# Before the first expansion: one written order per engine, a first half in pieces, and weight low parts taken by TensorE

## What was changed

- The plans repeated per stage are replaced by one list per engine, written out from the first piece to the last. SP, PE, DVE and ACT each walk their list in order; the last number of a piece is the half it belongs to. "up", "d0"/"d12", "g", "lo" and "hi" are the pieces of a slot.
- In half 0 the gates are loaded, squared, rooted and normalised in three groups of blocks (5, 5 and 6). The other halves are normalised whole.
- The lanes of a block are laid out chunk by chunk. The prefix is applied, the powers are squared and (in half 0) inverted per chunk; query and key products have separate pieces and semaphores, and so have their stores.
- The first dense layer's low parts are no longer VectorE's. TensorE multiplies the staged weights by the identity and the high part by the negated identity into one PSUM bank, and ScalarE copies the difference out as the low part. The six banks that are used are those of the expansion and its accumulators.
- Chunk 1 has transposed keys and queries in spare tiles of their own.
- At the point where VectorE takes the last low part of x of half 0, the old plans had run half 1 up to the first chunk's query and key products, and half 2 up to its scaling; the new list has run half 1 up to block 13 and nothing of half 2.

```diff
-GROUPS = [(0, 6), (6, 12), (12, 16)]
+CL = KT * CB
+
+GROUPS = [(0, 5), (5, 10), (10, BLK)]
+NG = len(GROUPS)
...
+SP_ORDER = [
+    ("a", 0, 1, 0), ("a", 1, 2, 0), ("a", 2, 3, 0), ("k", 0), ("q", 0, 0), ("v", 1, 0), ("v", 0, 0), ("a", 0, 3,
+    1), ("w", 0, 1, 0), ("w", 1, 2, 0), ("w", 2, 3, 0), ("w", 3, 4, 0), ("w", 4, 5, 0), ("w", 5, 6, 0), ("w", 6,
+    7, 0), ("w", 7, 8, 0), ("w", 8, 9, 0), ("w", 9, 10, 0), ("w", 10, 11, 0), ("q", 1, 0), ("store_q", 0, 0),
+    ("qT", 0, 0), ("store_q", 1, 0), ("q", 2, 0), ("store_k", 0, 0), ("qT", 1, 0), ("kT", 0, 0), ("w", 11, 12, 0),
...
-PE_PLAN = [
-    ["d0", "d12", "up"],
-    ["d0", "d12", ("kt", 0, 1), "up", ("a", 0, 0, 1), ("a", 0, 1, 1)],
-    ["d0", "d12", "up"],
-    [("y", 0, 1), ("st", 0, 1), "d0", "d12", "up"],
-    ["d0", "d12", ("kt", 1, 1), "up", ("a", 1, 0, 1)],
...
+PE_ORDER = [
+    ("cut", 0, 1, 0), ("cut", 1, 2, 0), ("cut", 2, 3, 0), ("cut", 3, 4, 0), ("cut", 4, 5, 0), ("cut", 5, 6, 0),
+    ("cut", 6, 7, 0), ("cut", 7, 8, 0), ("cut", 8, 9, 0), ("cut", 9, 10, 0), ("cut", 10, 11, 0), ("kt", 0, 0),
+    ("a", 0, 0, 0), ("a", 0, 1, 0), ("y", 0, 0), ("st", 0, 0), ("kt", 1, 0), ("cut", 11, 12, 0), ("a", 1, 0, 0),
+    ("a", 1, 1, 0), ("cut", 12, 13, 0), ("y", 1, 0), ("st", 1, 0), ("cut", 13, 14, 0), ("kt", 2, 0), ("a", 2, 0,
+    0), ("a", 2, 1, 0), ("y", 2, 0), ("st", 2, 0), ("cut", 14, 15, 0), ("cut", 15, 16, 0), "up", "up", "up", "d0",
+    "d12", "up", "d0", "d12", "up", "d0", "d12", "up", "d0", "d12", "up", "d0", "d12", "up", "d0", "d12", ("kt",
+    0, 1), "up", ("a", 0, 0, 1), ("a", 0, 1, 1), "d0", "d12", "up", ("y", 0, 1), ("st", 0, 1), "d0", "d12", ("kt",
...
-DVE_PLAN = [
-    ["lo", "g", ("block", 4, 2), ("mask", 0, 0, 1), ("mask", 0, 1, 1)],
-    ["lo", "g"],
-    [("block", 5, 2), ("qk", 2, 1), "lo", "g", ("block", 6, 2), ("state", 0, 1), ("block", 7, 2)],
-    [("block", 8, 2), "lo", ("block", 9, 2), "g", ("block", 10, 2), ("block", 11, 2), ("block", 12, 2)],
...
+DVE_ORDER = [
+    ("power_in", 0, 1, 0), ("power_in", 1, 2, 0), ("scale", 0, 0, 1, 0), ("scale", 1, 0, 1, 0), ("power_in", 2, 3,
+    0), ("scale", 2, 0, 1, 0), ("normalise", 0, 1, 0), ("scale", 0, 1, 2, 0), ("scale", 1, 1, 2, 0), ("block", 1,
+    0), ("block", 2, 0), ("block", 3, 0), ("block", 4, 0), ("scale", 0, 2, 3, 0), ("scale", 2, 1, 2, 0), ("scale",
+    1, 2, 3, 0), ("normalise", 1, 2, 0), ("scale", 2, 2, 3, 0), ("block", 5, 0), ("block", 6, 0), ("block", 7, 0),
+    ("block", 8, 0), ("block", 9, 0), ("normalise", 2, 3, 0), ("block", 10, 0), ("block", 11, 0), ("block", 12,
+    0), ("block", 13, 0), ("block", 14, 0), ("block", 15, 0), ("totals", 0), ("level", 0, 0), ("level", 1, 0),
+    ("level", 2, 0), ("level", 3, 0), ("level", 4, 0), ("apply", 0, 0), ("q", 0, 0), ("power", 0, 1, 0), ("apply",
+    1, 0), ("invert", 0, 0, 1, 0), ("invert", 1, 0, 1, 0), ("q", 1, 0), ("power", 1, 2, 0), ("kk", 0, 1, 0), ("k",
+    0, 0), ("invert", 0, 1, 2, 0), ("invert", 1, 1, 2, 0), ("kk", 1, 2, 0), ("apply", 2, 0), ("k", 1, 0), ("q", 2,
+    0), ("power", 2, 3, 0), ("power_in", 0, 3, 1), ("invert", 0, 2, 3, 0), ("invert", 1, 2, 3, 0), ("kk", 2, 3,
+    0), ("k", 2, 0), ("mask", 0, 0, 0), ("mask", 0, 1, 0), ("state", 0, 0), ("scale", 0, 0, 3, 1), ("scale", 1, 0,
+    3, 1), ("mask", 1, 0, 0), ("mask", 1, 1, 0), ("scale", 2, 0, 3, 1), ("xlo", 0, 0), ("normalise", 0, 3, 1),
+    ("state", 1, 0), ("carry", 1), ("block", 1, 1), ("block", 2, 1), ("block", 3, 1), ("mask", 2, 0, 0), ("mask",
+    2, 1, 0), ("xlo", 1, 0), ("block", 4, 1), ("block", 5, 1), ("block", 6, 1), ("block", 7, 1), ("state", 2, 0),
+    ("block", 8, 1), ("block", 9, 1), ("block", 10, 1), ("block", 11, 1), ("block", 12, 1), ("block", 13, 1),
+    ("xlo", 2, 0), ("block", 14, 1), ("block", 15, 1), ("totals", 1), ("level", 0, 1), ("level", 1, 1), "g",
...
+ACT_ORDER = [
+    ("squares", 0, 1, 0), ("squares", 1, 2, 0), ("root", 0, 1, 0), ("inverse", 0, 1, 0), ("squares", 2, 3, 0),
+    ("root", 1, 2, 0), ("root", 2, 3, 0), ("set", 0), ("inverse", 1, 2, 0), ("inverse", 2, 3, 0), ("nim", 0, 1,
+    0), ("w_hi", 0, 1, 0), ("w_hi", 1, 2, 0), ("w_hi", 2, 3, 0), ("w_lo", 0, 1, 0), ("w_lo", 1, 2, 0), ("nim", 1,
+    2, 0), ("w_lo", 2, 3, 0), ("w_hi", 3, 4, 0), ("w_hi", 4, 5, 0), ("w_lo", 3, 4, 0), ("nim", 2, 3, 0),
+    ("squares", 0, 3, 1), ("w_lo", 4, 5, 0), ("w_hi", 5, 6, 0), ("w_hi", 6, 7, 0), ("w_lo", 5, 6, 0), ("w_hi", 7,
+    8, 0), ("w_lo", 6, 7, 0), ("w_lo", 7, 8, 0), ("pow", 0, 1, 0), ("w_hi", 8, 9, 0), ("pow_inverse", 0, 1, 0),
+    ("pow", 1, 2, 0), ("w_hi", 9, 10, 0), ("w_lo", 8, 9, 0), ("pow_inverse", 1, 2, 0), ("w_hi", 10, 11, 0),
+    ("w_lo", 9, 10, 0), ("pow", 2, 3, 0), ("w_lo", 10, 11, 0), ("pow_inverse", 2, 3, 0), ("kt", 0, 0), ("root", 0,
+    3, 1), ("set", 0), ("inverse", 0, 3, 1), ("y", 0, 0), ("w_hi", 11, 12, 0), ("kt", 1, 0), ("w_hi", 12, 13, 0),
+    ("w_hi", 13, 14, 0), ("w_lo", 11, 12, 0), ("xhi", 0, 0), ("y", 1, 0), ("nim", 0, 3, 1), ("w_lo", 12, 13, 0),
+    ("kt", 2, 0), ("xhi", 1, 0), ("w_lo", 13, 14, 0), ("y", 2, 0), ("w_hi", 14, 15, 0), ("w_hi", 15, 16, 0),
+    ("w_lo", 14, 15, 0), ("xhi", 2, 0), ("w_lo", 15, 16, 0), ("a_load", 2), "up", "up", "hi", "up", ("squares", 0,
+    3, 2), "hi", "up", ("pow", 0, 2, 1), "hi", "up", ("pow", 2, 3, 1), ("pow_inverse", 0, 3, 1), "hi", ("root", 0,
...
+        cut_banks = acc + up
+        cut_mm = sem("cut_mm")
+        def halves(n):
+            parts = []
+            for src, hi, lo in moe_parts(w_in, w_out, wi, wo):
+                parts += [(hi[:, c:c + GT], lo[:, c:c + GT]) for c in range(0, src.shape[1], GT)]
+            return [(stage[:, n % 3, j * GT:(j + 1) * GT], *parts[2 * n + j], cut_banks[2 * (n % 3) + j])
+                    for j in range(2)]
+        def pe_cut(pe, first, end):
+            for n in range(first, end):
+                pe.wait_ge(w_hi_done, n + 1)
+                wait(pe, w_cut, n - 2)
+                for w, hi, _, bank in halves(n):
+                    nc.tensor.matmul(bank[:, :], ident[:, :], w, start=True, stop=False)
+                    nc.tensor.matmul(bank[:, :], minus[:, :], hi, start=False, stop=True).then_inc(cut_mm, 1)
+        def act_cut_lo(act, first, end):
+            for n in range(first, end):
+                act.wait_ge(cut_mm, 2 * n + 2)
+                for _, _, lo, bank in halves(n):
+                    last = nc.scalar.activation(lo, bank[:, :], ACT.Copy)
+                last.then_inc(w_cut, 1)
...
+        def keys(n):
+            return spare[0] if n == 1 else kT[:, :, :]
+
+        def queries(n):
+            return spare[1] if n == 1 else qT[:, :, :]
...
+        def act_squares(act, h, first, end):
+            if h == 0:
+                act.wait_ge(a_first[first], 16)
+            else:
+                act.wait_ge(a_loaded[h % 2], 16 * ((h + 1) // 2))
+            wait(act, normalised, NG * h)
+            cols = norm_cols(first, end)
+            nc.scalar.activation(wrk[:, :, cols], big[:, rows_of(h % 2), cols], ACT.Square)\
+              .then_inc(squared, end - first)
+
...
+        def dve_apply(dve, h, c):
+            at = scan_from(h) + K_APPLY + 3 * c
+            re, im = [chunk_lanes(big[:, row[h % 2], :], c, c + 1) for row in (RE, IM)]
+            run = pre[:, :, c * CB:(c + 1) * CB, :].rearrange("p r b k -> p r (b k)")
+            parts = prd.rearrange("p (j c a) -> p c j a", c=NCH, a=CL)
+            rest = parts[:, 2]
+            dims = [list(d) for d in rest.ap]
+            apart = bass.AP(tensor=rest.tensor, offset=rest.offset,
+                            ap=[dims[0], [im.offset - rest.offset, 2]] + dims[1:])
+            both = pair(big, h % 2).rearrange("p c (j a) -> p c j a", a=LANES)[:, :, :, c * CL:(c + 1) * CL]
             dve.wait_ge(scan_link, at)
-            for f, rows in enumerate((RE[h % 2], IM[h % 2])):
-                nc.vector.tensor_tensor(lanes(view[f]), lanes(wide(big[:, rows, cols], 1, 2)),
-                                        wide(pre[:, 1 - f:3 - f, :], 2, end - first), ALU.mult).then_inc(scan_link, 1)
+            nc.vector.tensor_tensor(parts[:, 0:2], wide(re, 1, 2), wide(run[:, 1:3], 2, BLK), ALU.mult)\
+              .then_inc(scan_link, 1)
+            nc.vector.tensor_tensor(apart, wide(im, 1, 2), wide(run[:, 0:2], 2, BLK), ALU.mult).then_inc(scan_link, 1)
             dve.wait_ge(scan_link, at + 2)
-            nc.vector.tensor_tensor(pair(big, h % 2)[:, :, cols], view[0], view[1], ALU.add)\
-              .then_inc(scan_link, 1)
-
-        def dve_power_in(dve, h):
-            dve.wait_ge(norm_act, 5 * h + 1)
-            nc.vector.tensor_tensor(wrk[:, 0, :], wrk[:, 0, :], wrk[:, 1, :], ALU.add).then_inc(norm_dve, 1)
-
-        def dve_scale(dve, h, m):
-            prod = prd[:, 0:SLOT]
+            nc.vector.tensor_tensor(both, parts[:, 0:2], apart, ALU.add).then_inc(scan_link, 1)
...
+        def dve_q(dve, n):
             h, c = n // NCH, n % NCH
             dve.wait_ge(q_loaded, 16 * (n + 1))
```

(79 more changed lines are left out.)

528 lines of the change are left out of this document (253 added, 275 removed), and 113 rows, old and new, of tables (ACT_ORDER, DVE_ORDER, PE_ORDER, SP_ORDER).

## The program it belongs to

```python
mag = np.sqrt(a_re * a_re + a_im * a_im)
scale = np.minimum(mag, 0.999) / (mag + 1e-06)
a_re_n, a_im_n = (a_re * scale, a_im * scale)
for t in range(S):
    ar, ai = (a_re_n[:, :, t, :, None], a_im_n[:, :, t, :, None])
    new_re = ar * S_re - ai * S_im
    new_im = ar * S_im + ai * S_re
    kv = np.einsum('bhd,bhe->bhde', k[:, :, t], v[:, :, t])
    S_re, S_im = (new_re + kv, new_im)
    y[:, :, t] = np.einsum('bhd,bhde->bhe', q[:, :, t], S_re)
h = x @ w_in                      # x: y as 3072 x 384, w_in 384 x 2048
g = np.where(h >= 1, h, np.where(h <= -1, 0.0, (h + 1) ** 2 / 4))
x = g @ w_out                     # 2048 x 384
xn = x / np.sqrt(np.mean(x * x, axis=-1, keepdims=True) + 1e-06) * rms_g
out = (silu(xn @ w_gate) * (xn @ w_val)) @ w_down     # 384 x 1536, 1536 x 384
```

## The kernel as it stood

| what | before |
|---|---|
| time, median of three | 1133.48 us |
| the profiled execution: its time, its span | 1134.46 us, 1132.9 us |
| PE busy, share of the span | 1008.5 us, 89% |
| DVE busy | 685.9 us, 61% |
| ACT busy | 514.1 us, 45% |
| DMA, mean | 88 GB/s, 99.24 MB |
| chain that ended last, by engine | PE 63%, DVE 16%, DMA 8%, ACT 7%, issue 4% |

### One profiled run, no edit

One profiled execution on the slowest core, in us unless ns is written; L12 is line 12 of the kernel. 1 busy time (PEld: TensorE's weight loads), 2 busy tenths in 40 slices (PEclk: granted clock), 3 DMA queues, 4 the chain that ended last, 5 costly groups with the idle time before them and its releaser, 6 DMA issues.

```text
span 1132.9 us, 14938 instructions
## 1 busy us (share of the span) xinstructions
PE 1008.5 (89%) x5832; PEld 908.2 (80%) x5832; DVE 685.9 (61%) x1207; ACT 514.1 (45%) x816; POOL 34.9 (3%) x34
## 2 busy tenths in 40 slices
PE   0035599999999999999999989999999999999996
PEld 0024599999999999999999988888888888888885
DVE  4988889989898998998634653423324224232221
ACT  5423466575765756655545752323233232222211
POOL 0000000000000000000000006000000000000000
PEclk9999999999999999999999999999999999999998
DMA  5356461724527245371621522010010100000000
GB/s 181 84 153 196 122 185 42 233 89 139 176 71 230 57 141 174 84 203 34 201 60 58 173 73 88 1 56 1 1 56 0 54 1 0 28 1 1 28 1 30
DMA packets 76473, 99.24 MB, mean 88 GB/s; under 512 B 4723, under 2 KB 60019, under 8 KB 75379
## 3 DMA queue, kind: packets, MB, share of 16 engines
q1 hardware_dynamic: 69266, 81.80, 24.2%
q10 hardware_dynamic: 7136, 16.52, 4.2%
HBM read 65.28 MB, written 33.03 MB: 87 GB/s over the span
## 4 chain that ended last, share of the span: by engine, by line
PE 63%; DVE 16%; DMA 8%; ACT 7%; issue 4%; ACTq 1%; SPq 0%; POOL 0%; DVEq 0%
PE s_val L1291 13%; PE s_gate L1291 13%; PE s_acc L1272 13%; PE f_acc L308 9%; PE f_up L299 8%; DMA f_big<-aP 4%; PE f_turn L804 2%; DMA kd<-f_kpk 2%; DVE f_ramp L722 1%; DMA f_qT<-qd 1%; DVE f_prd L563 1%; DVE f_prd L620 1%; DVE f_g_lo L727 1%; PE f_turn L835 1%; PE f_turn L822 1%
## 5 line engine op out<-in xcount | busy, mean ns | idle before, releaser
L1249 DVE TENSOR_TENSOR s_silu<-s_silu,s_val 128x512 f32<-128x512 f32 x72 | 49.5, 687 | 233.7 <-PE s_val L1291 233.7
L308 PE MATMUL f_acc<-f_g_hi,f_wo_hi 128*128 128x384 f32 x384 | 134.0, 349 | 5.3 <-DVE f_g_lo L727 5.3
L299 PE MATMUL f_up<-f_x_hi,f_wi_hi 128*128 128x384 f32 x384 | 132.4, 345 | 7.0 <-DVE f_x_lo L717 7.0
L299 PE MATMUL f_up<-f_x_hi,f_wi_lo 128*128 128x384 f32 x384 | 130.0, 339 | 0.0
L299 PE MATMUL f_up<-f_x_lo,f_wi_hi 128*128 128x384 f32 x384 | 129.8, 338 | 0.0
L308 PE MATMUL f_acc<-f_g_hi,f_wo_lo 128*128 128x384 f32 x384 | 129.1, 336 | 0.0
L308 PE MATMUL f_acc<-f_g_lo,f_wo_hi 128*128 128x384 f32 x384 | 129.1, 336 | 0.0
L1232 ACT ACTIVATE s_g_hi<-s_silu 128x512 fp32r<-128x512 f32 x72 | 45.5, 632 | 159.0 <-DVE s_silu L1249 159.0
L511 ACT ACTIVATE f_g_hi<-f_ramp 128x384 fp32r<-128x384 f32 x128 | 67.0, 523 | 94.3 <-DVE f_ramp L722 80.7
L1230 ACT ACTIVATE s_silu<-s_gate 128x512 f32<-128x512 f32 x72 | 43.0, 597 | 131.4 <-PE s_gate L1291 131.4
L504 ACT ACTIVATE f_ramp<-f_up,f_consts 128x384 f32<-128x384 f32 x128 | 73.4, 573 | 52.3 <-PE f_up L299 48.1
(11 more groups left out here) (120 smaller groups left out, 2118.4 us busy)
## 6 DMA issues: line engine op xcount, KB each, us to landing
qd<-f_qpk SPq DMA_DIRECT2D x24, 384.0 KB, 3.5
kd<-f_kpk SPq DMA_DIRECT2D x24, 384.0 KB, 4.0
f_kT<-kd SPq DMA_DIRECT2D x24, 384.0 KB, 3.6
f_qT<-qd SPq DMA_DIRECT2D x24, 384.0 KB, 4.4
f_big<-aP ACTq DMA_DIRECT2D x6, 1152.0 KB, 8.7
f_kk<-kP SPq DMA_DIRECT2D x8, 576.0 KB, 5.4
f_qraw<-qP SPq DMA_DIRECT2D x24, 192.0 KB, 3.8
f_v<-vP SPq DMA_DIRECT2D x24, 192.0 KB, 4.7
```

The lines of the kernel that those rows point to most:

```text
L299: last = nc.tensor.matmul(dst, w[:, i, k, :], xs[:, k, :], start=(k == 0 and w is wi[0] and xs is x[0]), stop=(k == KT - 1 and w is wi[1]))
L308: last = nc.tensor.matmul(acc[k][:, :], w[:, i, k * P:(k + 1) * P], g[:, t % LAG, :], start=(i == 0 and w is wo[0] and g is g_hi), stop=(i ...
L1249: nc.vector.tensor_tensor(silu[:, i % LAG, :], silu[:, i % LAG, :], ps_val[i % 2][:, :], ALU.mult)\
```

## Expected

The prediction took VectorE and waits from gates to x to bound the run-in, with TensorE and VectorE nearly full afterwards. 45 us earlier minus 13 us charged gave 32 us less, 1133.5 to 1101, rounded to 1100 us, range 1084 to 1116.

## Measured

Run time went up by 0.7%.

The changed kernel takes 1141.49 us (median of six runs, 1137.62 to 1144.18) against 1132.47 us before in the same comparison: a ratio of 1.007, with a 95% interval of 1.0053 to 1.0088. It is 9 us slower. The profiled execution took 1144.18 us, its span is 1142.6 us.

What follows compares the result with a forecast made beforehand.

Steps and rivals of the forecast that it cites:

- 32 us less: Whole kernel: 45 us gained at the first expansion minus 13 us charged to the first stage, 1133.5 to 1101 us.
- First expansion at 90 us, 45 us earlier: Run-in: 69 us of VectorE work left plus about 20 us idle put the first expansion matmul at 90 us.
- The change takes the low parts of the weights from VectorE, 15 us: Run-in: VectorE loses 7.6 + 7.6 = 15 us of weight low parts, leaving 96 us of recurrence work of 111.
- debt: About 27 us of VectorE's recurrence work for halves 1 and 2 moves from the run-in to behind the first expansion.
- The new lists pay about half of it in the first stage, 13 us: First stage: VectorE busy 61 + 14 = 75 us, stage about 80 us long instead of 67, charged at 13 us.
- the rest is spread over later stages, into the slack that VectorE has towards the end: Stages after the first: the remaining moved VectorE work fits into later slack; nothing was charged for it.
- The strongest way to slower: Run-in: weight pieces delay key transposes, first expansion no earlier than 125 us, four stages 5 us longer: 1143 us; slower 0.03.
- A rival: Stages: long because TensorE gets half its clock after the weight pieces; without their float32 product 1125 us or less; no chance given.

## Looking back

### Why the prediction was wrong

The change is 9 us slower because after an earlier start (34.7 us) the eight stages of the first layer last 44.7 us longer, 579.2 instead of 534.5: TensorE idles 31.8 us more and works 12.9 us longer, at a granted clock that falls after its gaps. The main cause that runs show is the written order of the pieces, which brings the recurrence work of later halves ahead of the activations that TensorE is waiting for. With the old per-stage plan put back from the third stage on for all engines, and all else as changed, the kernel took 1127.2 us instead of 1141.5, which is 5 us faster than before the change. That VectorE's list is the one that matters among them is argued from TensorE's waits. The second part is a slower operand layout of the query and key products: reading and writing neighbours instead took 7.1 us off, and both together 22.6 us, to 1118.9. The rest was not taken back by any run: with both, the eight stages still last 18.3 us longer than before the change, and the first two alone 20.8 us longer.

The prediction had 32 us less, and 9 us more were measured. By the profiled executions 10 us of the difference are the first expansion, 6 the first stage, and 26 the stages behind it.

- "First expansion at 90 us, 45 us earlier": it came at 99.9. VectorE's run-in work was about as reckoned (71.5 us busy against 69), but it idled 28 us, as before, and not 20. Nine of these lie between 60 and 80 us, where TensorE has the first attention work of half 0 at a granted clock of 0.57; in the whole run-in VectorE waits 8.6 us for attention matmuls. Leaving out the float32 matmuls of the weight pieces put the first expansion at 100.3, so they are not all that holds it; TensorE had the full clock for less of the run-in then, and what they cost by themselves stays open.
- "The change takes the low parts of the weights from VectorE, 15 us": it did, but the chunkwise layout made 96 query and key products 675 ns each instead of 553, 11.8 us in all. The prediction took their durations over from before. VectorE's busy total is 684.1 us against 685.9.
- The 27 us of recurrence work that move behind the first expansion were called a debt. "The new lists pay about half of it in the first stage, 13 us": it cost 18.7 us. By its list VectorE had 75 us of recurrence work there instead of 52, so most of the debt was paid in that one stage. TensorE's idle time grew by 13.7 us (16.7 against 2.9), and its waits for the low parts of the activations, which VectorE makes, by 13.4 (14.1 against 0.7); its busy time grew by 5.0. Which pieces of the list set the 18.7 us stays open: taking 6 us of work from its head shortened it by 1.8 us, and thinning the block scans of two halves, which lie further back in the first two stages, shortened neither this stage nor the kernel (1142.6 us).
- **The step that failed is "the rest is spread over later stages, into the slack that VectorE has towards the end".** The order does the opposite. It goes on at 64, 59, 60 and 65 us of recurrence work a stage, against 52 before. Over the first five stages that is 63 us more than before: 27 of debt, and 26 of work that the old plan leaves to the sixth and seventh stage, which have 18 and 7 us now where they had 41 and 10; the rest, 10 us, is by estimate the slower products. The second to fifth stage took 81.0, 73.5, 74.9 and 75.5 us instead of 68.9, 68.0, 70.9 and 67.7, a loss of 29.4 us of which the sixth gives 2.8 back. The prediction read the list as far as the first expansion and charged nothing behind the first stage. With the old pace from the third stage on, the third to sixth stage took 70.1, 70.0, 69.3 and 67.4 us, 2 us above the kernel before in all. The 12.1 us of the second stage are only in part shown to be the order's: with the same list and the same work it took 74.7 to 81.0 us in four profiles.
- The strongest way to slower, as the prediction had it, gave 1143 us: weight pieces hold the key transposes back, the first expansion comes no earlier than 125 us, and four stages last 5 us longer each. That its sum is near the measured 1141.5 us is luck. The first expansion came at 99.9 us, and without the float32 product of the weight pieces the kernel is no faster (1143.4 us). Only its second half happened, stages that last longer for VectorE's sake, and by more than it gave.
- A rival, that the half clock is what lengthens the stages and hangs on the weight pieces, fell with that run: its first stage had a granted clock of 0.87, against 0.88. That the half clock comes after TensorE's gaps is seen in the timeline; how much of the 44.7 us it adds of its own was not taken apart by a run.

### What to carry to other kernels

When work is moved behind a milestone to reach it sooner, sum the moved engine's list from milestone to milestone to the very end, not only up to the first one: an engine at 95% with the right total can still stop its consumer if work for later stands before work for now. A busy engine is not yet the path, either: 10 us of busy time taken from VectorE's full first two stages brought nothing, while a different order of the same work, on all engines, brought 14. Reprice every operation whose operand layout the change touches.

### What the runs showed of the hardware

**A stride of three floats in VectorE's innermost dimension is not free.** 128x384 float32 products took 552 ns with an innermost run of 8 neighbours, 671 ns (queries, one operand strided by 12 bytes) and 678 ns (keys, two operands), and 551 ns on runs of 24: the first strided operand costs 22%, the second next to nothing. The Trainium skill, "SBUF — State Buffer", section "Door 1: The DMA port swizzle", says that each access that crosses to a new line of 16 bytes pays a penalty, and that with float32 one can stride up to four elements for free. The trace differs on the second point: a stride of three elements cost 22%, and the measurement decides.

**TensorE's clock falls after its gaps.** Two stretches of the changed kernel:

```profile
112.00:118.00 6.00, 1.43 (x9) 1.11 (x7) 5.93 (x9) 3.88 (x7) 0.00 (x0) 0.81 0.57 164
118.00:124.00 6.00, 5.16 (x18) 4.84 (x18) 5.92 (x10) 3.87 (x5) 0.00 (x0) 0.62 0.35 98
```

After 1.43 us of work in 6 the granted clock is 0.62 in the next stretch, a mix of its two levels (0.5 is 1.2 GHz, 1.0 is 2.4 GHz), and nine matmuls of 384 columns take 3.2 us there instead of 1.8. So a wait is paid twice: once as a gap and once in slower matmuls behind it. The Trainium skill, "TensorE: Matmul & The Clock Gate", section "Wait — 56ns, not 53.3ns?", has back-to-back matmuls start N / 1.2 GHz apart when cold and N / 2.4 GHz plus 2.5 ns when warm; by estimate from it that is 320 and 162 ns for 384 columns. The trace agrees on the first, 0.32 us apart at 135 us in the kernel before, and is some 10 ns above the second, 0.17 to 0.18 from 145 us on.

**A granted clock of 1.00 ahead of the first full clock is not a measurement.** The kernel before reads 1.00 from 134.5 to 137.5 us, where its matmuls start 0.32 us apart; the distance between matmuls of one size settles which of the two levels a stretch had.
